# Attention and expert routing on one core: the early routing's exchanges between VectorE and TensorE moved to earlier places in the step

## The chip, the cores and the metric

The kernel runs on one core of one Trainium2 chip. The metric is the time of one launch in microseconds (us) on the device. Before the change the median of three runs is 1019.8 us (1018.17 to 1020.03). The input is fixed by the reference's generator, and all arithmetic is 32-bit float except small one-hot and code operands.

## The reference, cut to what matters

```python
scores = scale * np.matmul(q, k.transpose(0, 1, 3, 2))        # (4, 8, 576, 64) each
kth = np.partition(scores, -32, axis=-1)[..., -32:-31]        # 32nd largest of a row
scores = np.where(scores >= kth, scores, -1e9)
attn = np.exp(scores - scores.max(-1, keepdims=True)); attn /= attn.sum(-1, keepdims=True) + 1e-9
x = np.matmul(attn, v)                                        # rearranged to (4, 576, 512)
logits = x @ w_gate                                           # 8 experts
local_gate = sigmoid(x @ w_local)
for b in range(B):
    for s in range(S):
        fresh_e = argmax(logits[b, s])
        e = fresh_e if s == 0 or local_gate[b, s] < 0.5 else prev_e
        prev_e = e
        out[b, s] = softmax(logits[b, s])[e] * (relu(x[b, s] @ w1[e]) @ w2[e])   # 512 -> 1024 -> 512
```

Attention keeps the 32 largest scores of each row. Then every token goes through one of 8 experts. Which one is a recurrence along the sequence: a token takes its own best expert, or the expert of the token before it.

## The kernel before, in words

**Attention.** A pair of batches and a head make a unit, 16 in all. A unit has 9 tiles of 128 query rows (each batch gives 4 full tiles, and the two rests of 64 rows share one), so there are 144 tiles of 128x576 scores. Three tiles make a group, 6 groups make a round (two units), 8 rounds make the attention, 48 groups in all. Below, q counts the groups from the start of round 4: q 0 to 5 are round 4, and q 23 is the last. `STEPS` is 24. Rounds 1 to 3 are a loop on every engine. Round 4 is written out; VectorE runs rounds 5 to 7 in a loop again, the other engines have them written out.

For one tile, TensorE makes the scores (`scores`, L391) in banks 0 and 1 and ScalarE copies them to SBUF (`take`, L739). VectorE finds the 32 largest of each row in four passes of MAX8 (L950) with MATCH_REPLACE8 between them (L958): seven instructions a tile, 21 a group, from `largest`. GpSimd turns everything under the 32nd value into a large negative number with two instructions (`mask`, L1249 and L1252). ScalarE takes the exponential (L746), TensorE transposes the tile (`turn`, L401), ScalarE copies that (L754), TensorE multiplies with V (`values`, L430) and turns the result back (`turn_back`, L442), and ScalarE scales it into `x_sb` (L776).

**The order of a step** is written out by hand for each engine. In TensorE's step k of a round (L562 to L574) it is: scores of the first tile of group k+2; `values` of group k-1; `slot(r, k, 0)`; transposes of tile 0 of group k; scores of the second tile of group k+2; `turn_back`; transposes of tile 1; scores of the third tile of group k+2; `slot(r, k, 1)`; transposes of tile 2. ScalarE's step (L832 to L847) has the same two slots. VectorE's `largest` starts group q once the scores of all its three tiles lie in SBUF (wait on `evac`, L949) and once GpSimd has masked group q-2 (wait on `masked`, L940). GpSimd's `mask` handles the three tiles of group k; behind the first of them it does the small sums (`guard_sums`, `add_logits`) and then calls `early_moves` (L1254 to L1260). After the third tile come the biases of the next group (L1233).

**Early work.** After round 3 the first two batches are complete, so 8 of the expert tiles (one for each expert, `EARLY`), each of 128 tokens, are computed inside the remaining attention. First they need routing: `early_routes` on VectorE and on TensorE pass data back and forth. The hops are: the codes of the tokens as rows (TensorE L461 and L462); VectorE's scans for the expert of each token and the count (L1012 to L1020, signal `early_counted`); TensorE's matmul that gives each batch its base (L466, `early_base_ps`); VectorE's places (L1022 to L1025, `early_placed`); TensorE's turning of the places into columns (L470 to L479, `early_place_ps`); VectorE's marks (L1027 to L1039, `early_marked`); TensorE's matmuls that give the token of each lane (L481 to L485, `early_rows_ps`); and VectorE's `early_in`, `early_out` and `early_gate` (L1041 to L1046). Then GpSimd gathers the tokens of the first two tiles by indirect DMA (`early_gather`, L1205), waiting for `early_row_in` first (L1216 to L1221).

Then the 8 tiles run as 33 parts: one "turn" (the transposes of the first gathered tile, L495) and four for each tile: c = 0, 1, 2, 3. A part has about 8 matmuls of 512 columns (L512, L519), most with four transposes (L506), and a ScalarE copy or two (L779 to L808). `early_parts` spreads them evenly over the places (q, j) from q = `FROM` = 4 on, where j is 0 or 1 for the two slots of a step. The part c = 3 of tile t also makes ScalarE issue the load of another expert's weights (two DMAs of 2 MB, L802 and L803), and GpSimd writes the tile out by indirect DMA one step later (L1211).

```python
    at = [(q, j) for q in range(FROM, STEPS - 1) for j in range(SLOTS)][1:]
    parts = [("turn", 0)] + [(c, t) for t in range(EARLY) for c in range(CHUNKS)]
    for n, part in enumerate(parts):
        table.setdefault(at[n * len(at) // len(parts)], []).append(part)
```

**After attention** the tokens of the other two batches are routed, and the remaining tiles run through the experts one by one (TensorE L663 and L668, ScalarE L889, GpSimd L1302).

Of the kernel before, what the change touches and what calls it, by code (L numbers as in the profile page):

```python
# [31 lines left out]
ROUNDS = TOPK // 8  # L32
# [21 lines left out]
SLOTS = 2  # L54
# [18 lines left out]
def build(nc, qk, v, wg, w1, w2, ident, small, cand, tokid, out):  # L73
    with ExitStack() as ctx:
# [212 lines left out]


        def early_parts():
            at = [(q, j) for q in range(FROM, STEPS - 1) for j in range(SLOTS)][1:]  # L290
            parts = [("turn", 0)] + [(c, t) for t in range(EARLY) for c in range(CHUNKS)]
            table = {}
            for n, part in enumerate(parts):
                table.setdefault(at[n * len(at) // len(parts)], []).append(part)
            return table
# [72 lines left out]
        def _(pe):  # L368
# [88 lines left out]
            def early_routes(k, j):  # L457
                if (k, j) == (1, 1):
                    pe.wait_ge(idb_ready, 1)
                    pe.wait_ge(code_ready, 1)  # L460
                    code_rows(0, 6, 0)  # L461
                    code_rows(1, 6, 0).then_inc(early_code_ps, 1)  # L462
                elif (k, j) == (2, 1):
                    count = early_rows[0]
                    pe.wait_ge(early_counted, 1)
                    pe.matmul(ps[0:2 * 32, 7, LEFT:LEFT + 1], b_before[0:2 * 32, 0:2 * 32], count[:, S - 1:S],  # L466
                              start=True, stop=True).then_inc(early_base_ps, 1)
                elif (k, j) == (3, 0):
                    row = early_rows[2]
                    pe.wait_ge(early_placed, 1)  # L470
                    place = ps[:, 6, 0:TPU * GW].rearrange("p (c e) -> p c e", e=GW)
                    halves = place[:, 0:2 * FULL, :].rearrange("p (t j) e -> p t j e", t=2)
                    for c in range(FULL):
                        pe.matmul(halves[:, :, c, :], row[:, c * P:(c + 1) * P], pick[0:2 * 32, 0, :, :],
                                  start=True, stop=True)
                    for two in range(2):
                        mm = pe.matmul(place[LEFT * two:LEFT * two + LEFT, 2 * FULL, :], row[:, FULL * P:S],
                                       pick[0:2 * 32, 0, two, :], start=True, stop=True)
                    mm.then_inc(early_place_ps, 1)  # L479
                elif (k, j) == (3, 1):  # L480
                    pe.wait_ge(early_marked, 2)  # L481
                    for c in range(TPU):
                        mm = pe.matmul(ps[:, 7, 0:2 * E], early_lane_of[:, c, :], early_marks[:, c, :],
                                       start=c == 0, stop=c == TPU - 1)
                    mm.then_inc(early_rows_ps, 1)  # L485
# [424 lines left out]
        def _(dve):  # L910
# [92 lines left out]
            def early_routes(k, rnd):  # L1003
                c = slice(0, TPU)
                carried, fresh_row, placed = early_rows
                own, count, row = early_rows[1], early_rows[0], early_rows[2]
                low = slice(0, 2 * 32)
                if (k, rnd) == (2, 0):
                    dve.wait_ge(lg_added, BIAS + RDONE)
                    choose(c, False)  # L1010
                elif (k, rnd) == (2, ROUNDS - 1):
                    weigh(c, 1)  # L1012
                    codes = ps[low, 6:8, :].rearrange("p b n -> p (b n)")[:, 0:S]
                    dve.wait_ge(early_code_ps, 1)
                    step(dve.tensor_scalar(carried, codes, float(2 * E), None, ALU.is_ge))
                    step(dve.scalar_tensor_tensor(out=fresh_row, in0=carried, scalar=0.5, in1=codes,
                                                  op0=ALU.is_lt, op1=ALU.mult))
                    step(dve.tensor_tensor_scan(placed, carried, fresh_row, 0.0, ALU.mult, ALU.add))
                    step(dve.tensor_scalar(own, placed, eid[low, :], None, ALU.is_equal))
                    dve.tensor_tensor_scan(count, own, own, 0.0, ALU.add, ALU.max).then_inc(early_counted, 1)  # L1020
                elif (k, rnd) == (3, 2):
                    dve.wait_ge(early_base_ps, 1)  # L1022
                    step(dve.tensor_copy(base_sb[low, :], ps[low, 7, LEFT:LEFT + 1]))
                    dve.scalar_tensor_tensor(out=row, in0=count, scalar=base_sb[low, 0:1], in1=own, op0=ALU.add,
                                             op1=ALU.mult).then_inc(early_placed, 1)  # L1025
                elif (k, rnd) == (4, 0):
                    dve.wait_ge(early_placed, 1)  # L1027
                    dve.tensor_scalar(mine[low, :], row, float(P), None, ALU.is_gt)
                    place = ps[:, 6, 0:TPU * GW].rearrange("p (c e) -> p c e", e=GW)
                    dve.wait_ge(early_place_ps, 1)  # L1030
                    dve.wait_ge(tok_in, 16)
                    step(dve.tensor_copy(lane[:, c], place[:, :, E]))
                    step(dve.tensor_scalar(leq[:, c, :], place[:, :, 0:E], 0.5, None, ALU.is_gt))
                    dve.tensor_tensor(early_marks[:, :, 0:E], leq[:, c, :], by_expert(tok_sb[:, 0, c]), ALU.mult)
                    dve.tensor_tensor(early_marks[:, :, E:2 * E], leq[:, c, :], gates[:, c, :],
                                      ALU.mult).then_inc(early_marked, 1)
                    dve.tensor_tensor(early_lane_of, lanes[:, :].unsqueeze(1).to_broadcast([P, TPU, P]),
                                      lane[:, c].unsqueeze(2).to_broadcast([P, TPU, P]),
                                      ALU.is_equal).then_inc(early_marked, 1)  # L1039
                elif (k, rnd) == (4, ROUNDS - 1):  # L1040
                    dve.wait_ge(early_rows_ps, 1)  # L1041
                    step(dve.tensor_scalar(early_f[:, :], ps[:, 7, 0:E], float(SKIP), None, ALU.add))
                    dve.scalar_tensor_tensor(out=early_in[:, :], in0=early_f[:, :], scalar=float(SKIP),
                                             in1=early_f[:, :], op0=ALU.is_lt, op1=ALU.mult).then_inc(early_row_in, 1)
                    dve.tensor_copy(early_out[:, :], early_f[:, :]).then_inc(early_row_out, 1)
                    dve.tensor_copy(early_gate[:, :], ps[:, 7, E:2 * E]).then_inc(early_row_gate, 1)  # L1046
# [129 lines left out]
        def _(pool):  # L1176
# [36 lines left out]
                                        oob_is_err=False).then_inc(ey_out[t % 2], 16)  # L1213

            def early_moves(q):
                if q == FROM:  # L1216
                    pool.wait_ge(early_row_in, 1)
                    pool.wait_ge(x_out, 16 * B)
                    early_gather(0)
# [189 lines left out]
```

## Time and profile before

| | |
|---|---|
| runs shown | 1018.17, 1019.8, 1020.03 us |
| the profiled execution, its own time | 1019.15 us |
| its span, first to last instruction | 1017.3 us |
| mean granted TensorE clock | 0.84 of full speed |
| VectorE busy | 762.7 us (75%) |
| TensorE matmul busy | 793.1 us (78%) |
| GpSimd busy | 613.2 us (60%) |
| attention, by VectorE's groups | to about 739 us |
| routing of the rest, then the experts | about 739 to 1017 us |

The profile's page gives busy times and the longest groups; the trace gives each instruction with its start, its length and, in brackets, how long its engine had been idle before it and what released it. The span leaves out 1.85 us that the launch's own time has around it. Times of the trace are counted from the first instruction.

### The profile page before, as it was taken

The numbers are of one execution on the slowest core, as the hardware profiler recorded it, in microseconds if no ns is written. First come the engines' busy times: TensorE is split into PE (matmuls) and PEld (weight loads), VectorE is DVE, ScalarE is ACT, GpSimd is POOL, SyncE is SP. The second block draws the span as 40 slices with busy tenths as digits, with TensorE's granted clock in tenths as the row PEclk, the third lists the DMA queues.
The fourth block names the chain that finished last, engine by engine and source line by source line (L and its number), as shares of the span: only waits on it lengthen the run. The fifth ranks groups of instructions, "written<-read, shape, count | busy, mean of one in ns | idle before, by whom it ended". The sixth has DMA issues, their size and how long they took to land. (4 is left out here: it accounts for less than half of the span.)

```text
span 1017.3 us, 16009 instructions
## 1 busy us (share of the span) xinstructions
PE 793.1 (78%) x3938; PEld 450.7 (44%) x3939; DVE 762.7 (75%) x1624; ACT 418.3 (41%) x914; POOL 613.2 (60%) x557
## 2 busy tenths in 40 slices
PE   2576677657666666577998989979856999999996
PEld 1243444434333344354554555545543444444442
DVE  5999999999999999899999999899944111111110
ACT  2445554555555455335566556555540111111111
POOL 0878787788778777568789888888811111111111
PEclk8666776677777767657999999999966999999998
DMA  3091101010110104010424552472241055444500
GB/s 121 1 371 43 37 13 49 2 48 13 36 48 1 48 0 141 10 40 21 160 111 200 199 219 62 173 264 102 99 178 31 23 198 206 188 194 158 232 22 27
DMA packets 17498, 103.98 MB, mean 102 GB/s; under 512 B 2638, under 2 KB 5198, under 8 KB 13328
## 3 DMA queue, kind: packets, MB, share of 16 engines
q1 hardware_dynamic: 10560, 57.68, 15.2%
q10 hardware_dynamic: 3024, 34.21, 8.6%
q0 software_dynamic: 3840, 11.28, 3.1%
q8 instruction: 25, 0.41, 0.2%
q14 instruction: 49, 0.40, 0.1%
HBM read 93.72 MB, written 10.75 MB: 103 GB/s over the span
## 5 line engine op out<-in xcount | busy, mean ns | idle before, releaser
L1249 POOL TENSOR_SCALAR p_sb<-s_sb,top 128x576 f32<-128x576 f32 x141 | 314.3, 2229 | 96.6 <-DVE top L950 93.5
L950 DVE MAX8 top<-work 128x8 f32<-128x576 f32 x432 | 298.0, 744 | 0.0
L401 PE MATMUL ps<-id_sb,p_sb 128*128 128x128 f32 x720 | 131.5, 325 | 176.9 <-ACT p_sb L746 176.8
L1252 POOL TENSOR_TENSOR p_sb<-p_sb,s_sb 128x576 f32<-128x576 f32 x141 | 198.5, 1408 | 26.2 <-POOL p_sb L1249 24.5
L958 DVE MATCH_REPLACE8 work<-top,work 128x576 f32<-128x576 f32 x288 | 210.8, 742 | 0.0
L401 PEld LDWEIGHTS ps<-id_sb,p_sb 128*128 128x128 f32 x720 | 97.2, 166 | 224.0 <-issue 224.0
L1146 DVE TENSOR_SCALAR moe<-ps 128x512 f32<-128x512 f32 x30 | 20.7, 691 | 192.0 <-PE ps L663 192.0
L754 ACT ACTIVATE pT_sb<-ps 128x640 f32<-128x640 f32 x144 | 101.3, 704 | 104.1 <-PE ps L401 100.8
L391 PE MATMUL ps<-qk_sb 64*128 64x288 f32 (+1 forms) x640 | 138.2, 568 | 6.8 <-DMA qk_sb<-in_qk 5.8
L746 ACT ACTIVATE p_sb<-p_sb,nmax 128x576 f32<-128x576 f32 x144 | 110.8, 770 | 75.4 <-POOL p_sb L1252 74.9
L430 PE MATMUL ps<-pT_sb,v_sb 128*64 128x64 f32 (+5 forms) x1152 | 127.6, 390 | 9.2 <-ACT pT_sb L754 9.0
L1302 POOL DMA_INDIRECT out<-moe,now_out x15 | 15.3, 1017 | 185.4 <-ACT moe L889 185.4
L430 PEld LDWEIGHTS ps<-pT_sb,v_sb 128*64 128x64 f32 x1152 | 83.8, 183 | 69.6 <-issue 63.5
L663 PE MATMUL ps<-w_sb,moe 128*128 x240 | 109.4, 599 | 1.2 <-DMA w_sb<-in_w 0.9
L950 DVE MAX8 top<-s_sb 128x8 f32<-128x576 f32 x144 | 99.2, 743 | 12.3 <-ACT s_sb L739 7.1
L668 PE MATMUL ps<-w_sb,moe 128*128 x240 | 108.0, 592 | 0.0
L739 ACT ACTIVATE s_sb<-ps 128x576 f32<-128x576 f32 x144 | 93.0, 646 | 33.1 <-PE ps L391 29.3
L958 DVE MATCH_REPLACE8 work<-top,s_sb 128x576 f32<-128x576 f32 x144 | 105.4, 741 | 0.0
L884 ACT ACTIVATE moe<-ps 128x512 f32<-128x512 f32 x30 | 17.9, 597 | 153.3 <-PE ps L652 153.3
L391 PEld LDWEIGHTS ps<-qk_sb 64*128 64x128 f32 (+1 forms) x640 | 52.1, 215 | 39.8 <-issue 39.6
L663 PEld LDWEIGHTS ps<-w_sb,moe 128*128 128x128 f32 x240 | 44.8, 192 | 52.3 <-issue 52.2
L762 ACT ACTIVATE oT_sb<-ps 128x384 f32<-128x384 f32 x48 | 23.6, 491 | 96.7 <-PE ps L430 96.7
(153 smaller groups left out, 687.7 us busy)
## 6 DMA issues: line engine op xcount, KB each, us to landing
w_sb<-in_w SPq DMA_DIRECT2D x16, 2048.0 KB, 12.7
w_sb<-in_w ACTq DMA_DIRECT2D x16, 2048.0 KB, 10.8
qk_sb<-in_qk SPq DMA_DIRECT2D x16, 864.0 KB, 4.6
v_sb<-in_v SPq DMA_DIRECT2D x16, 320.0 KB, 2.9
x_dram<-x_sb SPq DMA_DIRECT2D x2, 1024.0 KB, 4.7
x_dram<-x_sb SPq DMA_DIRECT2D x2, 768.0 KB, 4.6
x_dram<-x_sb SPq DMA_DIRECT2D x2, 256.0 KB, 2.4
wg_sb<-in_wg ACTq DMA_DIRECT2D x1, 292.0 KB, 7.9
```

The source lines that it names most:

```text
L391: mm = pe.matmul(ps[o, bank + half, 0:HALF], qk_sb[d, a, two, q], qk_sb[d, a, two, S:S + HALF], start=True, stop=True)
L401: mm = pe.transpose(ps[:, bank + c // 4, (c % 4) * P:(c % 4 + 1) * P], p_at(n % GROUP)[:, c * P:(c + 1) * P], id_sb[:, :])
L430: mm = pe.matmul(ps[D * low:D * low + D, 4, q], v_sb[:, a, two, chunk, :], pT_sb[:, chunk, q], start=c == 0, stop=c == 2)
L663: return pe.matmul(ps[:, 1 + half, :], xT_sb[:, par, k, :], w1_sb[:, bass.ds(at1 + (k * F + half * 512), 512)], start=k == 0, stop=k == DC ...
L668: return pe.matmul(ps[:, 5 + par, :], hT_sb[:, f, :], w2_sb[:, bass.ds(at2 + f * MODEL, MODEL)], start=f == 0, stop=f == FC - 1)
L739: act.activation(s_at(n % RING).rearrange("p (h n) -> p h n", h=2), ps[:, bank:bank + 2, 0:HALF], ACT.Copy, scale=D ** -0.5).then_inc(evac, 1)
L746: act.activation(p_at(j)[:, 0:S], p_at(j)[:, 0:S], ACT.Exp, bias=nmax[:, k % 2, j:j + 1], accum_out=psum[:, k % 2, j:j + 1]).then_inc(p_do ...
L754: act.activation(pT_sb[:, :, j * P:(j + 1) * P], ps[:, bank:bank + 2, :].rearrange("p b (c q) -> p (b c) q", q=P)[:, 0:KC, :], ACT.Copy).t ...
L950: dve.max(top[:, par, j, rnd, :], src).then_inc(chain, 1)
L958: dve.match_replace(work[:, j, :], top[:, par, j, rnd, :], src, NEG).then_inc(chain, 1)
L1249: pool.tensor_scalar(p_at(j)[:, 0:S], s_at(n % RING), top[:, k % 2, j, ROUNDS - 1, 7:8], -BIG, ALU.is_lt, ALU.mult).then_inc(masked, 1)
L1252: pool.tensor_tensor(p_at(j)[:, 0:S], p_at(j)[:, 0:S], s_at(n % RING), ALU.add).then_inc(added, 1)
```

## The change

Three of VectorE's blocks and three of TensorE's go to earlier places, GpSimd's first gathers go one group earlier, and the list of places for the 33 parts keeps its first entry.

| hop | place before | place after |
|---|---|---|
| TensorE, base of each batch | (2, 1) | (2, 0) |
| VectorE, places | group 3 after pass 2 | group 3 after pass 0 |
| TensorE, places as columns | (3, 0) | (2, 1) |
| VectorE, marks | group 4 after pass 0 | group 3 after pass 2 |
| TensorE, tokens of the lanes | (3, 1) | (3, 0) |
| VectorE, `early_in` and the rest | group 4 after pass 3 | group 4 after pass 1 |
| GpSimd, wait and first two gathers | q = 4 | q = 3 |
| parts | 33 over 37 places from (4, 1) | 33 over 38 places from (4, 0) |

Passes are numbered from 0 to 3. By the list, the places without a part are (4, 0), (9, 0), (13, 1), (18, 0) and (22, 1) before, and (7, 1), (11, 1), (15, 0), (19, 0) and (22, 1) after. The last part is at (22, 0) in both.

```diff
--- before.py
+++ after.py
@@ -287,7 +287,7 @@
 
 
         def early_parts():
-            at = [(q, j) for q in range(FROM, STEPS - 1) for j in range(SLOTS)][1:]
+            at = [(q, j) for q in range(FROM, STEPS - 1) for j in range(SLOTS)]
             parts = [("turn", 0)] + [(c, t) for t in range(EARLY) for c in range(CHUNKS)]
             table = {}
             for n, part in enumerate(parts):
@@ -460,12 +460,12 @@
                     pe.wait_ge(code_ready, 1)
                     code_rows(0, 6, 0)
                     code_rows(1, 6, 0).then_inc(early_code_ps, 1)
-                elif (k, j) == (2, 1):
+                elif (k, j) == (2, 0):
                     count = early_rows[0]
                     pe.wait_ge(early_counted, 1)
                     pe.matmul(ps[0:2 * 32, 7, LEFT:LEFT + 1], b_before[0:2 * 32, 0:2 * 32], count[:, S - 1:S],
                               start=True, stop=True).then_inc(early_base_ps, 1)
-                elif (k, j) == (3, 0):
+                elif (k, j) == (2, 1):
                     row = early_rows[2]
                     pe.wait_ge(early_placed, 1)
                     place = ps[:, 6, 0:TPU * GW].rearrange("p (c e) -> p c e", e=GW)
@@ -477,7 +477,7 @@
                         mm = pe.matmul(place[LEFT * two:LEFT * two + LEFT, 2 * FULL, :], row[:, FULL * P:S],
                                        pick[0:2 * 32, 0, two, :], start=True, stop=True)
                     mm.then_inc(early_place_ps, 1)
-                elif (k, j) == (3, 1):
+                elif (k, j) == (3, 0):
                     pe.wait_ge(early_marked, 2)
                     for c in range(TPU):
                         mm = pe.matmul(ps[:, 7, 0:2 * E], early_lane_of[:, c, :], early_marks[:, c, :],
@@ -1018,12 +1018,12 @@
                     step(dve.tensor_tensor_scan(placed, carried, fresh_row, 0.0, ALU.mult, ALU.add))
                     step(dve.tensor_scalar(own, placed, eid[low, :], None, ALU.is_equal))
                     dve.tensor_tensor_scan(count, own, own, 0.0, ALU.add, ALU.max).then_inc(early_counted, 1)
-                elif (k, rnd) == (3, 2):
+                elif (k, rnd) == (3, 0):
                     dve.wait_ge(early_base_ps, 1)
                     step(dve.tensor_copy(base_sb[low, :], ps[low, 7, LEFT:LEFT + 1]))
                     dve.scalar_tensor_tensor(out=row, in0=count, scalar=base_sb[low, 0:1], in1=own, op0=ALU.add,
                                              op1=ALU.mult).then_inc(early_placed, 1)
-                elif (k, rnd) == (4, 0):
+                elif (k, rnd) == (3, 2):
                     dve.wait_ge(early_placed, 1)
                     dve.tensor_scalar(mine[low, :], row, float(P), None, ALU.is_gt)
                     place = ps[:, 6, 0:TPU * GW].rearrange("p (c e) -> p c e", e=GW)
@@ -1037,7 +1037,7 @@
                     dve.tensor_tensor(early_lane_of, lanes[:, :].unsqueeze(1).to_broadcast([P, TPU, P]),
                                       lane[:, c].unsqueeze(2).to_broadcast([P, TPU, P]),
                                       ALU.is_equal).then_inc(early_marked, 1)
-                elif (k, rnd) == (4, ROUNDS - 1):
+                elif (k, rnd) == (4, 1):
                     dve.wait_ge(early_rows_ps, 1)
                     step(dve.tensor_scalar(early_f[:, :], ps[:, 7, 0:E], float(SKIP), None, ALU.add))
                     dve.scalar_tensor_tensor(out=early_in[:, :], in0=early_f[:, :], scalar=float(SKIP),
@@ -1213,7 +1213,7 @@
                                         oob_is_err=False).then_inc(ey_out[t % 2], 16)
 
             def early_moves(q):
-                if q == FROM:
+                if q == FROM - 1:
                     pool.wait_ge(early_row_in, 1)
                     pool.wait_ge(x_out, 16 * B)
                     early_gather(0)
```

## Rows read from the trace of the kernel before

**Rows 1.** The page, part 1: each engine's busy us, share of the span, instructions.

```profile
PE 793.1 (78%) x3938; PEld 450.7 (44%) x3939; DVE 762.7 (75%) x1624; ACT 418.3 (41%) x914; POOL 613.2 (60%) x557
```

**Rows 2.** The page, part 4: the chain that ended last, by engine.

```profile
PE 21%; DMA 2%; issue 0%; POOL 0%; ACT 0%; SPq 0%; POOLq 0%; ACTq 0%
```

**Rows 3.** Waits of VectorE, 440 to 720 us: total us, times, longest.

```profile
DVE top L950 <- ACT s_sb L739: 3.9, 8, 0.8
DVE top L950 <- issue: 3.4, 1, 3.4
DVE top L950 <- POOL p_sb L1249: 1.6, 1, 1.6
```

**Rows 4.** Timeline of VectorE: start, length, instruction [idle before]; first MAX8 of groups 5, 7, 10, 11, 18.

```profile
452.14 2.08 DVE L950 MAX8 top<-s_sb 128x8 f32<-128x576 f32 x3
...
482.24 2.08 DVE L950 MAX8 top<-s_sb 128x8 f32<-128x576 f32 x3 [0.58 <-ACT s_sb L739]
...
527.49 2.08 DVE L950 MAX8 top<-s_sb 128x8 f32<-128x576 f32 x3 [0.37 <-ACT s_sb L739]
...
542.03 2.06 DVE L950 MAX8 top<-s_sb 128x8 f32<-128x576 f32 x3
...
649.39 2.08 DVE L950 MAX8 top<-s_sb 128x8 f32<-128x576 f32 x3 [3.44 <-issue]
```

**Rows 5.** Timeline of VectorE, 418 to 453 us: the early routing's blocks.

```profile
418.03 1.35 DVE L1020 TENSOR_TENSOR_SCAN moe<-moe 64x576 f32<-64x576 f32 x1
...
431.84 0.14 DVE L1023 COPY base_sb<-ps 64x1 f32<-64x1 f32 x1
...
432.75 2.06 DVE L950 MAX8 top<-work 128x8 f32<-128x576 f32 x3
...
438.89 0.44 DVE L1028 TENSOR_SCALAR mine<-moe 64x576 f32<-64x576 f32 x1
...
441.36 2.06 DVE L950 MAX8 top<-work 128x8 f32<-128x576 f32 x3
...
445.58 2.06 DVE L950 MAX8 top<-work 128x8 f32<-128x576 f32 x3
...
451.73 0.14 DVE L1042 TENSOR_SCALAR early_f<-ps 128x8 f32<-128x8 f32 x1
```

**Rows 6.** Timeline of GpSimd, 438 to 459 us.

```profile
438.62 0.24 POOL L1199 TENSOR_TENSOR lg_all<-lg_all,part 128x27 f32<-128x27 f32 x1 [0.18 <-POOL part L1195]
...
441.60 1.40 POOL L1252 TENSOR_TENSOR p_sb<-p_sb,s_sb 128x576 f32<-128x576 f32 x1 [0.18 <-POOL p_sb L1249]
...
455.31 0.23 POOL L1199 TENSOR_TENSOR lg_all<-lg_all,part 128x27 f32<-128x27 f32 x1 [0.18 <-POOL part L1195]
456.16 1.20 POOL L1205 DMA_INDIRECT moe<-x_dram,early_in  x1 [0.62 <-issue]
...
458.66 2.22 POOL L1249 TENSOR_SCALAR p_sb<-s_sb,top 128x576 f32<-128x576 f32 x1
```

**Rows 7.** Timeline of ScalarE, 446 us.

```profile
446.70 0.65 ACT L739 ACTIVATE s_sb<-ps 128x576 f32<-128x576 f32 x1 [0.55 <-PE ps L391]
```

**Rows 8.** Timeline of TensorE, 446 to 555 us.

```profile
446.50 4.02 PE L483 MATMUL ps<-moe 128*128 128x16 f32 x18
...
463.57 1.30 PE L401 MATMUL ps<-id_sb,p_sb 128*128 128x128 f32 x5 [4.67 <-ACT p_sb L746]
464.80 1.33 PE L391 MATMUL ps<-qk_sb 64*128 64x288 f32 x4
...
480.58 0.76 PE L391 MATMUL ps<-qk_sb 64*128 64x288 f32 x4
...
539.81 0.71 PE L391 MATMUL ps<-qk_sb 64*64 64x288 f32 x8
...
554.36 0.76 PE L391 MATMUL ps<-qk_sb 64*128 64x288 f32 x4
```

**Rows 9.** Stretch 640 to 646 us: busy by engine, then clock, DMA share, GB/s.

```profile
640.00:646.00 6.00, 5.80 (x34) 3.58 (x33) 5.95 (x12) 3.71 (x7) 5.54 (x5) 1.00 1.00 419
```

## Prediction

> **What bounds the kernel now.** I read four views, in this order. The page's busy times [rows 1]: no engine is full, so an average says nothing. The chain that ended last [rows 2]: its shares sum to less than a quarter and lie on TensorE, in the experts after about 770 us; they tell what bounds the end and nothing of the stretch that the change touches. VectorE's waits from 440 to 720 us [rows 3]: 8.9 us in ten waits, in 280 us. So VectorE bounds the attention, and everything after attention follows its last group. One microsecond that VectorE stands still is one microsecond of the time, unless a later wait of VectorE becomes shorter by it. Last, the starts of its groups [rows 4]: from 542.03 back to 527.49 is 14.54 us, a group with no wait. From 452.14 to 527.49 are five groups in 75.35 us, and 5 x 14.54 = 72.70: these five lose 2.65 us, in waits for ScalarE's copies of scores (`ACT s_sb` [rows 3]), which come behind TensorE's queue, full with early parts.
>
> **What is moved at no cost on VectorE.** The places block takes 432.75 - 431.84 = 0.91 us, the marks block 441.36 - 438.89 = 2.47 us, and the `early_in` block 452.14 - 451.73 = 0.41 us [rows 4, 5]. All three only change places among the same MAX8s. Group 3 ends 2.47 us later and group 4 is as much shorter, so group 4 still ends at 452.14.
>
> **TensorE's new waits.** The base matmul now stands ahead of the first transposes of group 2 and waits for VectorE's second scan, which ends at 418.03 + 1.35 = 419.38 [rows 5]. Queued behind it are that tile's transposes, the next scores, `turn_back` and all that follows in TensorE's order, and ScalarE waits for the transposes before it takes the next exponential. I place that step on its path: transposes 1.3, scores 1.3, copies and the exponential in between, so that the places' matmuls come at about 426.5 and end at about 428.4. VectorE asks for them after pass 2 of group 3, at 431.84 + 0.91 = 432.75: about 4.3 us of cover, cost nothing; without the cover each microsecond would be VectorE's. The last hop is 4.02 us of matmuls [rows 8]. It starts when the marks are done, 432.75 + 2.47 = 435.22, and ends at 439.3. VectorE asks at 445.58, the end of pass 1 of group 4 [rows 5]. Cost nothing. No hop stalls VectorE directly.
>
> **GpSimd's new wait: the cost.** `early_moves` stands behind the first of three tiles of a group. At q = 3 it waits for `early_in`, which comes after pass 1 of group 4: 445.58, plus nearly all of that block's 0.41 us [rows 5], so 446.0. GpSimd was done with the sums of q = 3 at 438.86 [rows 6]; with the marks block ahead of pass 3 of group 3 it is 2.47 us later, 441.33. It waits 4.6 us. Then the gathers: before, from the end of the sums at 455.54 to the next mask at 458.66 are 3.12 us [rows 6], of which up to 0.62 may fall into the wait. The second tile of group 3 is then masked from about 448.7 to 449.0 instead of from 438.9. Who waits for it? Its mask ended at 441.60 + 1.40 = 443.00 [rows 6], and then came the exponential, the transposes, and the scores of group 5's third tile, copied by 446.70 + 0.65 = 447.35 [rows 7]: 4.35 us of chain. Before, that was 4.8 us ahead of VectorE's start of group 5 (452.14). Now it ends about 9.8 to 10.1 us later, at 457.1 to 457.4. VectorE stands still for **5.0 to 5.3 us**; I take 5.0, as TensorE may run part of the chain faster. The bound from the other side: if only the mask itself were the limit (VectorE's wait on `masked`), the third tile's first instruction would end at 448.8 + (443.0 - 438.9) + 2.2 = 455.1 (the 2.2 by the 2.22 of the same instruction [rows 6]), 3.0 us. The copies come later than that, so they decide. The two gathers themselves were made before too; their 3.1 us lay in GpSimd's slack and now lie on the path. The wait for round 3's stores costs nothing, being long satisfied.
>
> **What is given back.** GpSimd's 4.6 us and VectorE's 5.0 us delay all later groups alike, but TensorE need not be as late. At q = 4 its third scores (464.80 before) come at about 469 to 470, 4 to 5 us later. Then one part more lies ahead of the next such place, as the list begins one place sooner: c = 0 and c = 1 in place of "turn" and c = 0. A stretch with c = 0 and c = 1 takes 554.36 - 539.81 = 14.55 us [rows 8], so the third scores of step 5 come at about 484.1, against 480.58 before [rows 8]. Group 7 could then start 482.24 - 480.58 = 1.66 us behind them [rows 4, 8], at 485.8. VectorE itself is ready for it at 452.14 + 5.0 + 2 x 14.54 = 486.2. TensorE is just not the limit there, nor, with the same number of parts from there on and an empty place at (7, 1), for groups 8 to 10. So VectorE's small waits of groups 6 to 10 vanish: -2.65. Behind group 18 the waits for `ACT s_sb` that remain are 3.9 - 2.65 = about 1.3 us [rows 3]; places (18, 0) and (19, 0) swap their part for none, and GpSimd and TensorE have the same work with a VectorE that comes later: -1.3, between 0 and -1.3. Groups 11 to 17 had no such waits to give back.
>
> **The other two waits** stand at the returns of VectorE's loop, at groups 12 (1.6) and 18 (3.4) [rows 3, 4]. Nothing that VectorE waits for by semaphore ends there. At the second one the load of expert weights runs until just before, with a DMA share of 1.00 and 419 GB/s [rows 9]. If VectorE comes later than that load, the wait may fall to the other's size, 3.4 - 1.6 = -1.8; if the load that is now made at (10, 1) instead of (11, 0) meets the first return, +1.8. I take 0 for the sum and keep both ends. In a sentence apart: the Trainium skill, DMA: Bandwidth & Descriptors, section on queues, rings and completion order, says that instruction refills use the same DMA engines, which take turns between their queues; this trace's two waits agree in sign.
>
> **The sum.** +5.0 - 2.65 - 1.3 = +1.05 us. The profiled execution took 1019.15 us, so 1020.2; the median of the runs shown lies 0.65 above it, so the forecast is **1020.8 us**. A measurement of this kernel can tell about 0.2% from no change, 2.0 us.
>
> **TensorE's clock, where a rule speaks against this.** After a 4.67 us idle stretch the five transposes take 1.30 us and four score matmuls 1.33; at 480.58 the same scores take 0.76 [rows 8]. So TensorE runs at 1.2 GHz after that gap and at 2.4 GHz later. With the change it idles for about 8 us, from `turn_back` (about 445) to the second transposes of group 3 (about 453.8). If it were at 1.2 GHz up to step 6, the third scores of steps 4 to 6 would be up to some 2 us later than I put them, by 0.57 for each set of transposes or scores, and groups 7 to 9 would give back nothing: the sum would be about +3. The Trainium skill, TensorE: Matmul & The Clock Gate, section "Why this matters for your kernels", says that a gap between bursts puts the engine back to half rate; by that rule this rival gains weight.
>
> **Rivals.** (A) *The stall is kept.* TensorE is late by the stall, slow after its gap, and has one part more ahead of group 7; VectorE goes on waiting for scores in groups 6 to 10. For: its stretches of two parts fill a group wholly (75.35 us for five groups). For too: the margin is small, 485.8 to 486.2. Against: that margin, and the empty place (7, 1). It decides once TensorE's third scores of step 5 come after about 484.6. Then the sum is +5.0 - (0 to 1.3), with the median's offset 1023.5 to 1024.8 us. Slower. Chance 0.29. (B) *A weight load meets the loop's return* at group 12: +1.05 + 1.8 = +2.85, 1022.6 us. Slower. For: the load moves one place up, to just behind group 11's end. Against: by my times it starts 1 us after the return. Chance 0.11. (C) *GpSimd's wait is covered.* If it came to its wait so late that only 1 us of VectorE's time were lost, the waits given back would win: 1.0 - 2.65 - 1.3 = -2.95, 1016.9 us, faster. For: before, at q = 4, it came to the gathers with no wait for them (0.62 by issue alone) [rows 6]. Against: at q = 3 it is done at 441.3 by the same rows. Chance 0.10. (D) The forecast, 0.50: the stall and the waits it fills nearly cancel. Its own range takes 5.0 to 5.3, 2.65 + 0 to 1.3, and -1.8 to 0 at the loop's return: -0.75 to +2.65 with the larger ends, 1019.0 to 1022.4.
>
> **Chances and range.** Faster by over 0.2%: C, 0.10. Slower: A and B, 0.40. Within: 0.50. The range is that of D, widened down half the way to C and up to A's end: 1018.2 to 1024.6 us.
>
> **What would show it.** In the changed profile, `early_in` at about 445.6, the first gather at about 446, the mask of group 3's second tile near 449 instead of 438.9, and VectorE's group 5 starting near 457 behind a wait of about 5 us for ScalarE's copy. Group 10 should start 2 to 3 us later than at 527.49, after groups of 14.5 us. I am wrong in the size if that wait is under 3 us, and wrong in what is given back if the five groups after it still take 75 us together, or if the waits behind group 18 stay.

## The result, and the profile after

| | before | after |
|---|---|---|
| median of 7 runs, us | 1020.03 (1017.41 to 1021.03) | 1017.0 (1015.43 to 1018.9) |
| ratio, 95% interval | | 0.9974 (0.9961 to 0.9986) |
| profiled execution; its span, us | 1019.15; 1017.3 | 1017.0; 1015.1 |

The changed kernel is 0.26% faster by the ratio of the two, 2.7 us (the medians lie 3.0 apart). The forecast was 1 us slower. The timeline of VectorE after the change: the first MAX8 of groups 4, 5, 10, 12, 17, 18 and 23 (start, length, instruction, idle before):

```profile
437.04 2.06 DVE L950 MAX8 top<-s_sb 128x8 f32<-128x576 f32 x3
...
456.87 2.08 DVE L950 MAX8 top<-s_sb 128x8 f32<-128x576 f32 x3 [4.79 <-ACT s_sb L739]
...
529.48 2.10 DVE L950 MAX8 top<-s_sb 128x8 f32<-128x576 f32 x3
...
560.26 2.08 DVE L950 MAX8 top<-s_sb 128x8 f32<-128x576 f32 x3 [1.63 <-POOL p_sb L1249]
...
633.10 2.11 DVE L950 MAX8 top<-s_sb 128x8 f32<-128x576 f32 x3
...
649.19 2.08 DVE L950 MAX8 top<-s_sb 128x8 f32<-128x576 f32 x3 [1.44 <-issue]
...
722.63 2.09 DVE L950 MAX8 top<-s_sb 128x8 f32<-128x576 f32 x3
```

Group 5 starts behind a wait of 4.79 us (452.14 before [rows 4]). Five groups to 529.48 take 72.61 us, 14.52 each, where they took 75.35. Group 18 starts behind 1.44 us instead of 3.44 [rows 4]. VectorE's waits from 440 to 720 us, to be put beside [rows 3]:

```profile
DVE top L950 <- ACT s_sb L739: 5.4, 2, 4.8
...
DVE top L950 <- POOL p_sb L1249: 1.6, 1, 1.6
...
DVE top L950 <- issue: 1.4, 1, 1.4
```

The eight small waits for `ACT s_sb` have become two, of which one is the 4.8 (group 5) and the other lies at group 20. The blocks of the early routing on VectorE, which answer to [rows 5]; none has a wait in front:

```profile
423.37 0.14 DVE L1023 COPY base_sb<-ps 64x1 f32<-64x1 f32 x1
...
432.67 0.44 DVE L1028 TENSOR_SCALAR mine<-moe 64x576 f32<-64x576 f32 x1
...
445.42 0.15 DVE L1042 TENSOR_SCALAR early_f<-ps 128x8 f32<-128x8 f32 x1
```

GpSimd, for [rows 6]: the end of the sums, the first gather behind a wait of 4.88 us, and the mask of group 3's second tile.

```profile
440.94 0.24 POOL L1199 TENSOR_TENSOR lg_all<-lg_all,part 128x27 f32<-128x27 f32 x1 [0.18 <-POOL part L1195]
...
446.06 1.20 POOL L1205 DMA_INDIRECT moe<-x_dram,early_in  x1 [4.88 <-DVE early_out L1045]
...
448.56 2.23 POOL L1249 TENSOR_SCALAR p_sb<-s_sb,top 128x576 f32<-128x576 f32 x1
```

TensorE, for [rows 8]: the base and the last hop with their waits, the transposes after its long gap, transposes at full clock, and the third scores of step 21.

```profile
419.36 0.37 PE L466 MATMUL ps<-moe,small_sb 64*64 64x1 f32 x2 [11.17 <-DVE moe L1020]
...
435.19 2.18 PE L483 MATMUL ps<-moe 128*128 128x16 f32 x18 [1.21 <-DVE moe L1037]
...
453.47 1.30 PE L401 MATMUL ps<-id_sb,p_sb 128*128 128x128 f32 x5 [8.20 <-ACT p_sb L746]
...
464.19 0.74 PE L401 MATMUL ps<-id_sb,p_sb 128*128 128x128 f32 x5 [0.92 <-ACT p_sb L746]
...
720.47 0.72 PE L391 MATMUL ps<-qk_sb 64*64 64x288 f32 x8
```

The same third scores in the kernel before:

```profile
722.69 0.72 PE L391 MATMUL ps<-qk_sb 64*64 64x288 f32 x8
```

Set against the kernel before, VectorE's group starts (in us; the two written-out kernels are those of the experiments) give the ledger of the change:

| start of group | 5 | 10 | 17 | 18 | 23 | span |
|---|---|---|---|---|---|---|
| before | 452.14 | 527.49 | 631.33 | 649.39 | 724.33 | 1017.3 |
| after | 456.87 | 529.48 | 633.10 | 649.19 | 722.63 | 1015.1 |
| after - before | +4.7 | +2.0 | +1.8 | -0.2 | -1.7 | -2.2 |
| before, rounds written out | 452.41 | 526.65 | 629.76 | 644.28 | 717.76 | 1009.1 |
| after, rounds written out | 456.99 | 529.63 | 632.52 | 647.05 | 720.38 | 1012.7 |
| difference | +4.6 | +3.0 | +2.8 | +2.8 | +2.6 | +3.6 |

Up to group 17 the change loses 1.8 us, near the forecast. Between 17 and 18 lies the return in VectorE's loop, and there it gains 2.0. After it, it gains 1.5 more. In the lower half the last column overstates: the profiled run of the written-out kernel before was the fastest of its five, 1.9 us under its median. The medians of the two lie 1.7 us apart.

### The profile page after: what moved, and what is told of

It is laid out like the page before. It is cut to its first block and busy times, and to the rows that moved or that the text cites. A ratio compares the mean times of both kernels' runs of the same rounds, so it can differ in the third digit from the quotient of the medians.

```text
span 1015.1 us, 16009 instructions
## 1 busy us (share of the span) xinstructions
PE 791.4 (78%) x3938; PEld 447.7 (44%) x3939; DVE 761.8 (75%) x1624; ACT 418.3 (41%) x914; POOL 613.3 (60%) x557
## 5 line engine op out<-in xcount | busy, mean ns | idle before, releaser
L950 DVE MAX8 top<-work 128x8 f32<-128x576 f32 x432 | 302.5, 776 | 0.0
L958 DVE MATCH_REPLACE8 work<-top,work 128x576 f32<-128x576 f32 x288 | 213.9, 774 | 0.0
L430 PE MATMUL ps<-pT_sb,v_sb 128*64 128x64 f32 (+5 forms) x1152 | 125.2, 382 | 6.2 <-ACT pT_sb L754 6.2
L430 PEld LDWEIGHTS ps<-pT_sb,v_sb 128*64 128x64 f32 x1152 | 80.2, 175 | 67.5 <-issue 60.5
## 6 DMA issues: line engine op xcount, KB each, us to landing
w_sb<-in_w SPq DMA_DIRECT2D x16, 2048.0 KB, 12.6
```

The source lines that it names most:

```text
L430: mm = pe.matmul(ps[D * low:D * low + D, 4, q], v_sb[:, a, two, chunk, :], pT_sb[:, chunk, q], start=c == 0, stop=c == 2)
L950: dve.max(top[:, par, j, rnd, :], src).then_inc(chain, 1)
L958: dve.match_replace(work[:, j, :], top[:, par, j, rnd, :], src, NEG).then_inc(chain, 1)
```

## The experiments

Times are medians. Kernels ran on several chips, each set beside the kernel before on the same chip, so kernels of different sets are compared by their ratios to it.

**1. The gathers behind the third tile** (GpSimd's wait and two gathers of q = 3 called at the end of group 3's masks):

```diff
+            def first_moves(q):
                 if q == FROM - 1:
                     pool.wait_ge(early_row_in, 1)
...
+                        if j == 2 and isinstance(r, int) and r >= ROUND0:
+                            first_moves(GROUPS * (r - ROUND0) + k)
```

> The changed kernel, with GpSimd's wait for early_in and its first two gathers moved from behind the first tile of group 3 to behind the third. Theory (the stall of 4.8 us in VectorE's group 5 comes from that wait and the gathers, and nothing else): GpSimd reaches the gathers near 448.5 us without waiting, VectorE's group 5 starts at about 452 with no wait, and groups 6 to 10 get back some of the small waits for scores, as TensorE's queue now matters again: 0 to 3 us of the 4.8. Time 1 to 5 us below the changed kernel. Rival (VectorE's groups 6 on are bound by TensorE's work, so a stall ahead of them is free): group 10 starts at about 529.5 as in the changed kernel and the time is the same within 1 us.

Measured: 1013.1 us, ratio 0.9925 (0.9911 to 0.9939). GpSimd: end of the third mask, first gather, next mask.

```profile
447.56 1.41 POOL L1254 TENSOR_TENSOR p_sb<-p_sb,s_sb 128x576 f32<-128x576 f32 x1 [0.18 <-POOL p_sb L1251]
...
449.13 1.19 POOL L1205 DMA_INDIRECT moe<-x_dram,early_in  x1 [0.17 <-issue]
...
451.99 2.22 POOL L1251 TENSOR_SCALAR p_sb<-s_sb,top 128x576 f32<-128x576 f32 x1
```

VectorE's group 5 in the same kernel:

```profile
452.18 2.06 DVE L950 MAX8 top<-s_sb 128x8 f32<-128x576 f32 x3
```

No wait stands before the gather (0.17 is by issue) and none before group 5. So the 4.8 us come from GpSimd's wait and gathers, as the prediction said. By the medians the time falls by 3.9 us against the changed kernel. The profiled run, the slowest of its five, does not show where: small waits come back (4.0 us for `ACT s_sb` in five waits from group 7 to 22), and VectorE's group 23 starts at 722.56, beside 722.63 in the changed kernel. In the kernels of experiment 7, whose waits at the returns are gone, the same move brings group 23 forward by 4.6 and 4.7 us and the median by 4.3 and 4.5 (e8 against e4, e17 against e12), so there the stall comes back whole.

**2. VectorE's rounds 5 to 7 written out**, in the kernel before (e3) and the changed one (e4):

```diff
-            with dve.Fori(ROUND0 + 1, UNITS // 2) as r:
+            for r in range(ROUND0 + 1, UNITS // 2):
                 largest(r, False)
```

> The kernel before, with VectorE's rounds 5 to 7 written out instead of looped. Theory (the waits of 1.6 us at group 12 and 3.4 us at group 18 are VectorE's returns in its loop, not semaphores): both vanish, and 2 to 5 us of the time with them, less what TensorE's queue then holds back. Rival (they are waits for scores or masks that the trace names badly): they stay.

> The changed kernel, with VectorE's rounds 5 to 7 written out. Theory (of the 2.7 us gained, 2.0 are the shorter wait at group 18's loop return): against the kernel before with the same edit it is 0 to 1.5 us faster, not 2.7. Rival (the gain is the list of parts and the earlier hops, and the loop's return is chance): it is 2 to 3 us faster than that kernel, as between the looped ones.

Measured: 1012.87 us (ratio 0.9927, 0.9914 to 0.9940) and 1014.54 us (0.9945, 0.9932 to 0.9958). All that is left of VectorE's waits ahead of MAX8 from 396 to 760 us, in e3 and in e4 (total, times, longest):

```profile
DVE top L950 <- ACT s_sb L739: 2.6, 7, 0.8
```

```profile
DVE top L950 <- ACT s_sb L739: 6.3, 4, 4.8
```

The waits at groups 12 and 18 are gone in both, so they were the loop's returns. The kernel before gains 7.0 us, more than the 5.1 us of the two waits. And the order is turned round: without the returns the change makes the kernel 1.7 us slower, and the fastest of e4's five runs (1014.12) is slower than the slowest of e3's (1013.41). The ledger's lower half shows it group by group. Both theories of my expectation for e4 had it faster than e3, and that was wrong.

**3. The old list of places** in the changed kernel (e5), and the same with the rounds written out (e9):

```diff
-            at = [(q, j) for q in range(FROM, STEPS - 1) for j in range(SLOTS)]
+            at = [(q, j) for q in range(FROM, STEPS - 1) for j in range(SLOTS)][1:]
```

> The changed kernel with the old list of 37 places for the parts, so that only the hops and the first gathers are earlier. Theory (the new list fills TensorE's idle time at group 18 by a part at (18, 0), and the end of the attention is set by TensorE's queue): groups 19 to 22 show again waits of about 0.4 to 0.8 us each, and TensorE's third scores of step 21 come about 1.5 to 2 us later than in the changed kernel, 720.5; time 1 to 2.5 us above it. Rival (VectorE coming later is what removed the late waits): those waits stay gone, and the time is within 0.7 us of the changed kernel.

> The changed kernel with the old list of places and VectorE's rounds 5 to 7 written out. With the loop's returns gone, what is left between this and the changed kernel written out (1014.5 us) is what the list does to TensorE's queue. Theory (of the 6 us that the old list cost, 1.9 are the longer return at group 18 and some 3.5 to 4 TensorE's idle time near group 18 and the waits of groups 20 to 22): 3 to 4.5 us above it. Rival (it is all the meeting of load and return): within 1 us of it.

Measured: e5 1022.95 us, ratio 1.0029 (1.0017 to 1.0042); e9 1017.35 us, ratio 0.9984 (0.9972 to 0.9995), against 0.9945 of e4. The hops and gathers alone make the kernel slower by 3 us; the list is what pays, 0.39% where no return takes part (2.8 us by the medians). VectorE's waits in e5 from 600 to 735 us:

```profile
DVE top L950 <- POOL p_sb L1249: 3.3, 1, 3.3
...
DVE top L950 <- ACT s_sb L739: 3.0, 3, 1.7
```

The first is the return at group 18, 3.3 us again, and the second the three late waits (0.48, 1.69, 0.81). In e5 the load was issued at 636.45 and in the changed kernel at 633.41, with VectorE at group 17 at 633.62 and 633.10:

```profile
636.45 0.33 ACTq L802 DMA_DIRECT2D w_sb<-in_w  x1
```

```profile
633.41 0.34 ACTq L802 DMA_DIRECT2D w_sb<-in_w  x1
```

The part that issues it, c = 3 of tile 4, stands at (15, 1) in both lists. But in the new list the place ahead of it, (15, 0), is empty, so the part and the load come 3 us sooner. For groups 6 to 10 the list makes no difference: with the old one VectorE goes from 457.12 (group 5) to 529.84 (group 10) without a wait, 72.72 us.

```profile
457.12 2.08 DVE L950 MAX8 top<-s_sb 128x8 f32<-128x576 f32 x3 [4.79 <-ACT s_sb L739]
...
529.84 2.08 DVE L950 MAX8 top<-s_sb 128x8 f32<-128x576 f32 x3
```

In e9 VectorE's group 23 starts at 720.58, like 720.38 in e4, so there the list's gain lies behind VectorE. From VectorE's last MAX8 to the first transposes of the experts (L644) it is 40.28 us in e9 and 39.06 in e4. That is 1.2 us of the gain; where the rest lies is not shown.

**4. Without the weight load behind tile 4**, in the kernel before (e6) and the changed one (e13). 16 columns of each matrix are loaded instead, and tile 6 uses what lay there, so its result is wrong.

```diff
-                    act.dma_start(w1_sb[:, k * DC * F:(k + 1) * DC * F], w1[e]).then_inc(loaded, 16)
...
+                    n1, n2 = (16, 16) if t == 4 else (DC * F, FC * MODEL)
+                    act.dma_start(w1_sb[:, k * DC * F:k * DC * F + n1], w1[e][:, 0:n1]).then_inc(loaded, 16)
...
```

> The kernel before, where ScalarE's load of expert weights behind tile 4 (two DMAs of 2 MB, issued at 634 us) is cut to 16 columns each, so that tile 6 is computed with the wrong weights. Theory (VectorE's return in its loop at group 18 takes 3.4 us because this load fills the DMA engines until it comes there): that wait falls to 1.4 to 1.8 us, the one at group 12 stays at 1.6, and VectorE's group 18 starts 1.6 to 2.0 us earlier; the time is 1 to 2.5 us lower, unless TensorE's queue holds it. Rival (the return's length is chance, or hangs on GpSimd's scatter and gather there): it stays above 3 us.

> The changed kernel with the load behind tile 4 cut to 16 columns, so that tile 6 is computed with the wrong weights. Theory (the load matters to the time only through the loop's return at group 18, which it already misses in the changed kernel): return still about 1.4 us, time within 1 us of the changed kernel, 1017.0, and within 1.5 us of the kernel before without that load, 1016.3: the change's gain is gone once the load is. Rival (the load slows more than the return, or the change gains by something else): 2 to 3 us below 1016.3.

Measured: e6 1016.29 us, ratio 0.9971 (0.9960 to 0.9982); e13 1017.65 us, 0.9988 (0.9977 to 0.9999). VectorE's group 18 in e6:

```profile
647.15 2.08 DVE L951 MAX8 top<-s_sb 128x8 f32<-128x576 f32 x3 [1.42 <-issue]
```

The return falls from 3.44 to 1.42 us in the kernel before, and the late groups 18 to 23 take 73.49 us instead of 74.94. In the changed kernel the load's removal gains nothing (0.9988 against 0.9974, the intervals overlap). The DMA engines in stretches of 2 us, the kernel before (after the busy times: clock, DMA share, GB/s):

```profile
644.00:646.00 2.00, 1.93 (x14) 1.41 (x15) 1.95 (x3) 1.57 (x3) 1.73 (x3) 1.00 1.05 449
...
646.00:648.00 2.00, 2.00 (x6) 0.87 (x5) 0.00 (x0) 2.00 (x8) 1.91 (x2) 1.00 0.39 164
```

and the changed kernel:

```profile
644.00:646.00 2.00, 1.11 (x9) 0.83 (x9) 2.00 (x6) 1.62 (x4) 1.97 (x1) 0.99 0.88 367
...
646.00:648.00 2.00, 2.00 (x9) 1.25 (x6) 1.75 (x3) 1.36 (x3) 1.67 (x3) 0.50 0.17 66
```

Before, VectorE ends group 17 at 645.95 with the load at full rate (1.05, 449 GB/s); after, at 647.75, with it at 0.17 and running out. VectorE is 1.8 us later and the load was issued 0.7 us sooner (634.15 before). The other traces in which the code ahead of the loop has the same length fall in line (us; e14, in experiment 6, has a spare tile and no added instruction):

| kernel | load issued | VectorE ends group 17 | from one to the other | wait at group 18 |
|---|---|---|---|---|
| e5, old list | 636.45 | 648.24 | 11.8 | 3.32 |
| before | 634.15 | 645.95 | 11.8 | 3.44 |
| e14, before with a spare tile | 634.34 | 646.89 | 12.6 | 2.68 |
| e1, gathers behind the third tile | 632.30 | 646.01 | 13.7 | 1.76 |
| after | 633.41 | 647.75 | 14.3 | 1.44 |
| e6, no load | | 645.73 | | 1.42 |

So the shorter return comes from this phase between two engines, and e5 shows that a later VectorE alone does not bring it: there it is as late, and the load is as late too. With the load out of both kernels, the changed one is slower by 0.17%, 1.7 us. That difference by itself is not clear of noise, as the intervals overlap, but it goes the way of experiments 2 and 6.

**5. A delay of VectorE alone** in the kernel before: seven unused MAX8s behind `early_gate` in group 4, looped (e7) and written out (e10).

```diff
+                    for _ in range(7):
+                        step(dve.max(spare[:, :], wg_sb[:, 0:S]))
```

> The kernel before, with seven unused MAX8s of 128x576 on VectorE behind early_gate in group 4, each waited for, some 5.3 us of work. Theory (VectorE's small waits for scores in groups 6 to 10 are TensorE's queue, and a delay ahead of them fills them): group 5 starts near 457.5, group 10 only 2.5 to 3 us later than 527.49, and with the return at group 18 then behind the weight load, the late waits shorter, the time is 1 to 3 us above the kernel before if that return stays at 3.4 us and about equal if it falls to 1.5. Rival (only the earlier parts filled those waits): the waits of groups 6 to 10 stay at 2.2 us, and the time rises by 4 to 5.5 us.

> The kernel before with VectorE's rounds 5 to 7 written out and the seven unused MAX8s behind early_gate. The loop's returns are gone, so this shows by itself what 5.3 to 5.8 us of VectorE time in group 4 cost. Theory (2 to 3 us of them fill waits that TensorE's queue causes anyway, the rest is kept): 2 to 4 us above the kernel before written out, 1012.9, so 1015 to 1017 us. Rival (TensorE bounds the attention from group 6 on, VectorE's delay is free): within 1 us of 1012.9.

Measured: e7 1017.06 us, ratio 0.9977 (0.9967 to 0.9987); e10 1017.09 us, 0.9980 (0.9971 to 0.9989), against 0.9927 of e3. With 5.8 us of useless work added, the looped kernel became 2.3 us faster. Its profile (the slowest of its ten runs, 1022.08 us) has no return wait over 0.3 us at group 18; as that run is slower than the kernel before, it does not show where the median gains. Written out, the same work costs 5.4 us, nearly all of it: group 5 is 5.4 us late, group 10 3.9, group 23 5.7. So what VectorE's small waits give back to a delay at first is lost again here. It stays given back in the kernels with the earlier hops and gathers, and with either list: e4 is +4.6 us at group 5 and +2.6 at group 23, e9, with the old list, +4.3 and +2.8 (all against e3). Whether the hops or the gathers do it was not tried apart. I expected 2 to 4 us; by the ratios that missed clearly, by the medians (4.2) just.

**6. The place of VectorE's code.** Seven tiny memsets in VectorE's idle time at the start (e11 before, e12 changed), which needs a spare tile of 8 columns; the tile alone (e14); three (e15) and one memset (e16).

```diff
+            for n in range(7):
+                dve.memset(spare[:, :], 0.0).then_inc(rt, 1)
+                dve.wait_ge(rt, n + 1)
...
             dve.wait_ge(consts_in, 64)
```

> The kernel before with seven tiny memsets, each waited for, in VectorE's idle time ahead of the constants' arrival. They add no time, but move all of VectorE's later instructions by as many places as the seven MAX8s did. Theory A (the loop's return costs what the weight load leaves it, whatever the place of the code): group 18's return still takes about 3.4 us, the time is within 1 us of the kernel before. Theory B (the return's length hangs on where the code lies, which is why it was gone in the profile with the seven MAX8s): the returns at groups 12 and 18 shrink below 0.5 us and the time falls by 2 to 5 us.

> The changed kernel with the same seven tiny memsets. Theory A: as the changed kernel, 1017.0 within 1 us, 2 to 3 us below the padded kernel before. Theory B: the returns at groups 12 and 18 shrink here too, and with them what the change gained; against the padded kernel before it is 0 to 2 us slower, as between the two written out.

> The kernel before with the spare tile of 8 columns, and no added instruction. If the place of the code is what matters, it is as the kernel before: the wait at group 18's return about 3.4 us, the time within 1 us. If the shifted tiles matter, it is near 1013.2 us as with the memsets.

> Three memsets in place of seven. If the return's length goes by the place of the loop's code, it may be long or gone here, and the time goes with it: near 1019 us with both returns, near 1013 with none, nothing else; the sum of the waits at groups 12 and 18 tells the time within 1.5 us.

> One memset. As for three: by the place of the code, a shift this small should most likely leave the returns as in the kernel before, 1.6 and 3.4 us, time within 1 us of it. If any added instruction takes the returns away, 1013 us.

| | memsets | median, us | ratio to before, 95% |
|---|---|---|---|
| e14, before | 0 | 1019.19 | 0.9997 (0.9984 to 1.0009) |
| e16, before | 1 | 1021.9 | 1.0028 (1.0018 to 1.0039) |
| e15, before | 3 | 1023.9 | 1.0051 (1.0034 to 1.0069) |
| e11, before | 7 | 1013.22 | 0.9949 (0.9936 to 0.9961) |
| e12, changed | 7 | 1015.46 | 0.9970 (0.9960 to 0.9980) |

VectorE's waits ahead of MAX8 in e11, 440 to 720 us; both waits at the returns are gone:

```profile
DVE top L956 <- ACT s_sb L740: 3.9, 9, 0.8
```

Instructions' own DMA packets in the kernel before and in e11:

```profile
q14 instruction: 49, 0.40, 0.1%
```

```profile
q14 instruction: 39, 0.32, 0.1%
```

With one memset (e16), at groups 12 and 18:

```profile
557.23 0.76 DVE L956 MAX8 top<-s_sb 128x8 f32<-128x576 f32 x1 [1.61 <-POOL p_sb L1253]
...
559.46 1.42 DVE L956 MAX8 top<-s_sb 128x8 f32<-128x576 f32 x2 [1.47 <-issue]
...
651.34 0.76 DVE L956 MAX8 top<-s_sb 128x8 f32<-128x576 f32 x1 [3.57 <-issue]
...
653.27 1.42 DVE L956 MAX8 top<-s_sb 128x8 f32<-128x576 f32 x2 [1.17 <-issue]
```

With three (e15), at the same groups:

```profile
559.38 2.08 DVE L956 MAX8 top<-s_sb 128x8 f32<-128x576 f32 x3 [3.90 <-issue]
...
652.61 2.08 DVE L956 MAX8 top<-s_sb 128x8 f32<-128x576 f32 x3 [5.50 <-ACT s_sb L740]
```

The waits of e16 come in two pieces each, one of them behind the first MAX8 of the body, where no semaphore stands. That it is the fetching of instructions is what these rows suggest: ten packets fewer where it is gone, longer when the DMA engines are full. The profile pages of the other kernels agree. The count is 49 in each of the nine kernels whose returns have their waits, 43 in the five that are written out, and 39 or 40 in the four with seven added instructions ahead of the loop (e7, e11, e12, e17). It does not tell the length of a wait: e15 and e16 have 49 as well. Both kernels of the change have 49 packets and 1624 instructions on VectorE, so the change does not seem to move the loop's code. Padded alike, the change is again slower, by 2.2 us. My guess that one memset would leave the returns as they were was wrong: it makes them 3.1 and 4.7 us, and three make them 3.9 and 5.5.

**7. The best of both:** gathers behind the third tile, with the rounds written out (e8) and with seven memsets (e17).

> The changed kernel with its first gathers behind the third tile of group 3 and VectorE's rounds 5 to 7 written out. Theory (the two edits take away different waits of VectorE, 4.8 us in group 5 and 3.1 us at the loop's returns; TensorE's queue then holds back part): 1 to 4 us below the better of the two single edits, 1009 to 1012 us. Rival (TensorE's work bounds groups 6 to 22 once VectorE has no stall): no gain over the kernel before with VectorE written out, 1012.9 us, within 0.8 us.

> The changed kernel with its first gathers behind the third tile of group 3, and the seven memsets. Theory (stall and returns both gone, by a few instructions only): as that kernel with VectorE written out, 1010.3 within 1.5 us. If the memsets' gain were chance of the one kernel: near 1013.1, as without them.

Measured: e8 1010.25 us, ratio 0.9919 (0.9905 to 0.9932); e17 1010.97 us, 0.9921 (0.9903 to 0.9938). Both beat the kernel before by 0.8% and the changed one by 0.5%. In their profiles VectorE's group 23 starts at 715.77 and 716.46, against 720.38 in e4 and 721.17 in e12, the same kernels with the old place of the gathers. Set against the kernel before the two edits add up in part only: e3 alone had 0.9927.

## Why the prediction was wrong, point by point

- *Hops cost nothing on VectorE.* Right. TensorE waited 11.17 us for the count and 1.21 for the marks, and no VectorE block waited.
- *Stall of 5.0 to 5.3 us in group 5 by GpSimd's wait.* Right in place and cause (experiment 1), 4.8 in size. GpSimd waited 4.88 for my 4.6, and the gathers took 2.5 us instead of 3.1: the 0.62 fell into the wait. The wait and the gathers were not tried apart.
- *Given back in groups 6 to 10: 2.65.* Measured 2.7, and TensorE was not the limit there, as I said. Of my reasons the list is not needed: e5, with the old list, gives back 2.6 just so. TensorE was sooner than I had it, with the third scores of step 5 at 481.90, not 484.1.
- *Given back behind group 18: 1.3.* Measured 1.5 up to group 23, and 0.5 more behind it (TensorE's third scores of step 21 at 720.47, before at 722.69). The term was too small because I took a loss of length (2.65) from a sum of waits (3.9). By the same measure as for groups 6 to 10, the five groups from 649.39 to 724.33 took 74.94 us before, 2.2 over 72.70. I gave the wrong reason too. A later VectorE with the same work elsewhere does not do it: e5 still has 3.0 us of late waits. And e6 gets 1.45 of it in the kernel before, by leaving out the load alone.
- *The loop's returns: 0, with -1.8 and +1.8 as ends.* **This is the step that failed.** It was -2.0: the wait at group 18 went from 3.44 to 1.44 us, and the one at group 12 stayed at 1.63. I had read the cause of the 3.4 us rightly, but took the middle of two ends where I had the means to choose. My condition was only that VectorE come later than the load. What brought it about is that the load did not become late with it: the new list leaves (15, 0) empty ahead of the part that issues it, so it was issued 0.7 us sooner while VectorE came 1.8 later. With the old list (e5) the load is 2.3 us later and the wait 3.3. I had looked at the empty places (7, 1), (18, 0) and (19, 0), and not at this one.
- *The sum.* With the measured terms it is +4.7 - 2.7 - 2.0 - 1.5 - 0.5 = -2.0, beside -2.2 in the spans. The returns are 2.0 of the 3.3 us by which my sum missed that; the late waits are 0.7, the stall 0.3. By itself the failed step would have left the forecast at 1018.8 us, inside the range. The rest comes from the late waits and from the 0.65 that I added to pass from the profiled run to the median: after the change the profiled run was the median.
- *Rival A*, the stall kept, did not happen; TensorE came in time. *Rival B*, a load in the first return, did not either: that return stayed at 1.63. *Rival C* had the right sign by another way; GpSimd's wait was not covered.
- *TensorE's clock.* The granted clock was 0.94 from 436 to 438 us and 0.50 (1.2 GHz) from 438 to 461, so it had fallen ahead of the gap of 8.20 us, while TensorE was idle for 3.86 (up to 441.23). The transposes after the long gap took 1.30 us, and 0.74 at 464.19 at full clock. The end of VectorE's stall ran at the low clock, as the same work did before: from the end of the second tile's mask to the copy's end it was 4.36 us, and 4.35 before. At full clock its transposes and scores would be about 1.1 us shorter (an estimate: 1.30 - 0.74 and 1.24 - 0.72), so the clock is part of the 4.8 us. It did not last up to step 6, as this rival needed; instead the kernel before was at 0.50 from 462 to 474, in and after its gap of 4.67, where the changed one was at full clock from 463 to 473. The Trainium skill's rule (TensorE: Matmul & The Clock Gate, "Why this matters for your kernels"), that a gap between bursts puts the engine back to half rate, agrees with the fall at 438, and it did not decide.
- The range missed by 1.2 us on the side where I had left 0.10. It was built on single terms' ends, but without letting all of them fall on one side. Its ends do not quite follow their own rule either: half the way from 1019.0 to 1016.9 is 1018.0, and A's end is 1024.8.

## What to carry to other kernels

A small gain next to a loop's return is no proof of the edit: make the comparison again with the loop written out, or with the code moved by a few idle instructions. Here that turned 0.26% faster into about 0.2% slower. When a wait has no semaphore behind it, look at what else fetches at that time, and which of your engines moves against it. And give an in-order engine its new wait behind the work that others need, not in front: moving it by two tiles was worth 3.9 to 4.5 us by the medians of three pairs of kernels, and 2.7 to 5.0 by their ratios to the kernel before.

## What the runs showed of the hardware that I had not expected

- VectorE's return in a loop of six groups costs 1.4 to 1.8 us in quiet (groups 12 and 18, and at 187 and 276 us), and 2.7 to 3.4 us when a 4 MB weight load ends just there (e14, before, e5). Three more instructions ahead of the loop made it 3.9 and 5.5 us, seven took it away. Such small edits move the kernel by up to 1% (e15 against e11).
- The trace names these waits after whatever event came last (a mask of GpSimd, a copy of ScalarE, or "issue").
- Written out, the same rounds have no such wait at all.
